# Two levels of a gated scan through four places of the TensorE array, copied out by ScalarE

**Trace summary.** One profiled execution on the slowest core, in us unless ns is written; L12 is line 12 of the kernel. 1 busy time (PEld: TensorE's weight loads), 2 busy tenths in 40 slices (PEclk: granted clock), 3 DMA queues, 4 the chain that ended last, 5 costly groups with the idle time before them and its releaser, 6 DMA issues.

```text
span 1076.7 us, 19206 instructions
## 1 busy us (share of the span) xinstructions
PE 1015.5 (94%) x7816; PEld 828.8 (77%) x7816; DVE 547.0 (51%) x745; ACT 445.2 (41%) x808; POOL 450.8 (42%) x368
## 2 busy tenths in 40 slices
PE   2477899999999999999999999999999999999997
PEld 2465677778778777877788888888888888888886
DVE  7965965884686488568736532223222222222221
ACT  3439538544753855375336532122222222222221
POOL 3956962763564476447327422121221212212121
PEclk9569999999999999999999999999999999999999
DMA  9423005003300600220043110010010010000000
GB/s 357 158 72 145 1 2 216 31 2 124 122 1 2 216 30 2 82 107 2 2 177 131 45 39 22 1 59 1 1 59 1 1 59 1 30 1 1 30 1 29
DMA packets 17367, 63.52 MB, mean 59 GB/s; under 512 B 1920, under 2 KB 2176, under 8 KB 16512
## 3 DMA queue, kind: packets, MB, share of 16 engines
q1 hardware_dynamic: 17280, 62.30, 15.8%
HBM read 52.85 MB, written 9.44 MB: 58 GB/s over the span
## 4 chain that ended last, share of the span: by engine, by line
PE 83%; issue 5%; DVE 5%; ACT 3%; POOL 3%; DMA 1%; SPq 0%; POOLq 0%; ACTq 0%; DVEq 0%
PE acc L445 10%; PE acc L447 10%; PE acc L446 10%; PE bank L473 7%; PE bank L471 7%; PE bank L472 7%; PE hid L431 6%; PE bank L344 5%; PE hid L432 5%; PE hid L433 5%; DVE scores L748 3%; PE hid L473 2%; PE hid L472 2%; PE hid L471 2%; PE bank L376 2%
## 5 line engine op out<-in xcount | busy, mean ns | idle before, releaser
L939 POOL TENSOR_TENSOR g_lo<-prod,g_hi 128x512 fp32r<-128x512 f32 x72 | 93.1, 1293 | 347.4 <-ACT g_hi L650 347.4
L932 POOL TENSOR_TENSOR g_lo<-act_tmp,g_hi 128x512 fp32r<-128x512 f32 x96 | 140.5, 1463 | 188.8 <-ACT g_hi L611 188.8
L837 DVE TENSOR_TENSOR sig<-sig,bank 128x512 f32<-128x512 f32 x72 | 49.6, 688 | 275.9 <-ACT sig L644 275.9
L748 DVE COPY_PREDICATED scores<-mask,bank 64x512 f32<-64x512 int32 x144 | 134.2, 932 | 28.4 <-PE bank L344 26.6
L650 ACT CAST g_hi<-prod 128x512 fp32r<-128x512 f32 x72 | 44.9, 624 | 247.6 <-PE acc L447 247.6
L892 POOL TENSOR_TENSOR keys<-keys,gates 128x512 f32<-128x512 f32 x82 | 110.2, 1343 | 44.1 <-PE bank L344 32.7
L611 ACT CAST g_hi<-act_tmp 128x512 fp32r<-128x512 f32 x96 | 59.6, 621 | 164.1 <-DVE act_tmp L825 164.1
L344 PEld LDWEIGHTS bank<-right_q,keys 128*64 128x64 f32 x2304 | 81.0, 150 | 58.8 <-issue 54.6
L344 PE MATMUL bank<-right_q,keys 128*64 128x64 f32 x2304 | 91.0, 238 | 36.0 <-ACT right_q L546 28.1
L445 PE MATMUL acc<-g_hi,wout_hi 128*128 128x512 f32 x288 | 117.0, 406 | 8.0 <-POOL g_lo L932 8.0
L431 PE MATMUL hid<-x_hi,win_hi 128*128 128x512 f32 x288 | 119.0, 413 | 4.0 <-DVE act_tmp L825 4.0
(11 more groups left out here) (80 smaller groups left out, 1851.6 us busy)
## 6 DMA issues: line engine op xcount, KB each, us to landing
gates<-in_f_dram SPq DMA_DIRECT2D x12, 512.0 KB, 5.3
queries<-in_q_dram SPq DMA_DIRECT2D x12, 512.0 KB, 5.4
keys<-in_k_dram SPq DMA_DIRECT2D x12, 512.0 KB, 4.7
values<-in_v_tok_dram SPq DMA_DIRECT2D x6, 1024.0 KB, 8.8
q_tok<-in_q_tok_dram SPq DMA_DIRECT2D x12, 384.0 KB, 8.6
k_tok<-in_k_tok_dram SPq DMA_DIRECT2D x12, 384.0 KB, 9.0
x_dram<-x_out SPq DMA_DIRECT2D x6, 768.0 KB, 3.9
x_raw<-x_dram SPq DMA_DIRECT2D x6, 768.0 KB, 5.5
```

The lines of the kernel that those rows point to most:

```text
L748: last = dve.copy_predicated(o, level_mask(li, half), t[rows(half), :].rearrange("p (x b r) -> p x b r", x=BP, r=m))
L932: pool.tensor_tensor(g_lo[:, c % RING, :], act_tmp[:, 2 + c % 2, :], g_hi[:, c % RING, :].bitcast(F32), ALU.subtract).then_inc(g_lo_done, 1)
```

**Old kernel.**

- median of 3 runs: 1078.5 us
- the profiled execution: 1078.47 us, span 1076.7 us
- busy over the span: PE 94%, VectorE 51%, ScalarE 41%, GpSimd 42%
- 27 to 80 us (unit 0's levels, little MLP work): PE 31.41 us, VectorE 43.03, ScalarE 23.11, GpSimd 39.13 of 53; granted clock 0.61
- 80 to 190 us: PE 99.04 us of 110; granted clock 0.98
- 300 to 405 us (one unit of the first MLP, with a unit of the scan): PE 103.99 us, VectorE 76.78, ScalarE 57.82, GpSimd 60.69 of 105; clock 1.00

**Computes.**

```
# 4 batches, 8 heads, 768 tokens, head width 48, all float32
f = 1.0 / (1.0 + np.exp(-f_logit))
for t in range(S):
    state = f[:, :, t, :, None] * state + np.einsum('bhd,bhe->bhde', k[:, :, t], v[:, :, t])
    y[:, :, t] = np.einsum('bhd,bhde->bhe', q[:, :, t], state)
x = y by tokens                      # 3072 x 384
h = x @ w_in                         # 384 -> 2048
g = where(h >= 1, h, where(h <= -1, 0, (h + 1) ** 2 / 4))
x = g @ w_out                        # 2048 -> 384
g = x @ w_gate; val = x @ w_val      # 384 -> 1536
out = (g * sigmoid(g) * val) @ w_out # 1536 -> 384
```

**Change tried.** The level of 32 and the last level are no longer steps of two groups. `whole` does the level of 32 for all 16 pairs in one bank: the weights are the 32 left keys of each half, and the results go into four places of 32 rows. `last_level` takes keys of one head (64 rows) as weights and the queries themselves, without `right_q`, so each of its matmuls is a 64 x 64 place with 64 columns; it fills two banks in one visit. Both are copied out by ScalarE. The scaling of queries and keys after them stands in one half-chunk each (`scale`, `turn`). The mask of level 32 and a wait of the merge on the scaled queries are gone.

```diff
-STEPS = 2 * NL
+SCALES = 2 * NL
+COPIES = 2 * (NL - 1)
+STEPS = 2 * (NL - 2)
+WHOLE0 = STEPS
+LAST0 = WHOLE0 + 1
+Y0 = LAST0 + 2
-DVE_A_UNIT, ACT_A_UNIT = STEPS + 2, B
+DVE_A_UNIT, ACT_A_UNIT = STEPS + 2, 3 + B
-USUAL = Plan(own=(-9, -8), diag=(-8, -7), place=(-6, -5, -4, -3), sigmoid=(-2, -1), gated=(-1, 0),
-             step=(1, 3, 5, 7, 8, 9, 10, 12, 13, 14, 15, 17, 18, 19), last_merge=21,
...
+def usual(step, whole, last, y, **others):
+    after = (whole, whole, last, last)
+    p = Plan(own=(-9, -8), diag=(-8, -7), place=(-6, -5, -4, -3), sigmoid=(-2, -1), gated=(-1, 0),
+             copy=tuple(h - 1 for h in step + (whole, whole)), step=step, take=tuple(h + 1 for h in step),
+             scale=step + after, turn=step + after, whole=whole, whole_take=whole + 1, last=last, last_take=last + 1,
...
+USUAL = usual((1, 3, 5, 7, 8, 9, 10, 12, 13, 14), 16, 18, 21)
+SECOND = usual((6, 8, 9, 10, 11, 12, 13, 14, 16, 17), 19, 21, 23, place=(0, 2, 3, 4), sigmoid=(3, 4), gated=(4, 5))
...
-                else:
-                    last = pe.matmul(of(a, s)[rows(x % 2), x // 2 * P:(x // 2 + 1) * P], keys[:, bp, 0:HALF],
-                                     right_q[:, bp].rearrange("p s e t -> p (s e t)"), start=True, stop=True)
...
+        def whole(a):
+            free(a, WHOLE0)
+            pe.wait_ge(q_copied, (a + 1) * COPIES)
+            pe.wait_ge(k_scaled, a * SCALES + STEPS)
+            for x in range(BP):
+                for half in range(2):
+                    q = 2 * half + x % 2
+                    last = pe.matmul(of(a, WHOLE0)[Q * q:Q * (q + 1), x // 2 * R:(x // 2 + 1) * R],
+                                     keys[:, x, half * HALF:half * HALF + Q],
+                                     right_q[:, x, half].rearrange("p e t -> p (e t)"), start=True, stop=True)
+            last.then_inc(filled, 1)
+
+        def last_level(a):
+            for e in range(2):
+                free(a, LAST0 + e)
+            pe.wait_ge(q_scaled, a * SCALED_A_UNIT + SCALES)
+            pe.wait_ge(k_scaled, a * SCALES + SCALES - 2)
+            for x in range(BP):
+                for e in range(2):
+                    last = pe.matmul(of(a, LAST0 + e)[rows(x % 2), x // 2 * HALF:(x // 2 + 1) * HALF],
+                                     keys[rows(e), x, 0:HALF], queries[rows(e), x, HALF:P], start=True, stop=True)
+            last.then_inc(filled, 2)
...
+        def take_whole(a):
+            act.wait_ge(filled, fill(a, LAST0))
+            act.wait_ge(dve_took, a * DVE_A_UNIT + STEPS)
+            t = bank[fill(a, WHOLE0) % 3]
+            for half in range(2):
+                for par in range(2):
+                    q = 2 * half + par
+                    o = scores[half * HALF:half * HALF + Q, par::2, :, half * HALF + Q:(half + 1) * HALF]
+                    i = t[Q * q:Q * (q + 1), :].rearrange("p (x e t) -> p x e t", e=2, t=Q)
+                    last = act.copy(o, i)
+            last.then_inc(act_took, 1)
+
+        def take_last(a, e):
+            act.wait_ge(filled, fill(a, Y0))
+            act.wait_ge(dve_took, a * DVE_A_UNIT + STEPS)
+            t = bank[fill(a, LAST0 + e) % 3]
+            for par in range(2):
+                last = act.copy(scores[rows(0), par::2, e, HALF:P], t[rows(par), :].rearrange("p (x t) -> p x t", t=HALF))
+            last.then_inc(act_took, 1)
...
-            else:
-                for e in range(2):
-                    o = group(scores, g)[rows(0), e::2, :, HALF:P].rearrange("p x e (s t) -> p x s e t", s=2)
-                    i = t[rows(e), :].rearrange("p (x s e t) -> p x s e t", s=2, e=2, t=HALF // 2)
-                    for x in range(BP // 4):
-                        last = dve.tensor_copy(o[:, x], i[:, x])
...
-            pool.wait_ge(filled, fill(a, s + 1))
+            if s < STEPS:
+                pool.wait_ge(filled, fill(a, s + 1))
+            else:
+                pool.wait_ge(filled, fill(a, LAST0 if s < COPIES else Y0))
...
-            pool.wait_ge(q_scaled, a * SCALED_A_UNIT + 2 + s + 1)
```

More of the change, by code:

```diff
@@ L33 @@
 PIECE = 2 * DM
-Y0 = STEPS
+WHOLE0 = STEPS
+LAST0 = WHOLE0 + 1
+Y0 = LAST0 + 2
 TK0 = Y0 + B
@@ L41 @@
 FILLS = KV0 + 2
-LAST_FILLS = STEPS + B
-DVE_A_UNIT, ACT_A_UNIT = STEPS + 2, B
-SCALED_A_UNIT = 2 + STEPS
+LAST_FILLS = TK0
+DVE_A_UNIT, ACT_A_UNIT = STEPS + 2, 3 + B
+SCALED_A_UNIT = 2 + SCALES
 HS = 32
 H_FIRST = -9
-Plan = namedtuple("Plan", "own diag place sigmoid gated step last_merge y y_out tk tk_out kv state state_place")
-USUAL = Plan(own=(-9, -8), diag=(-8, -7), place=(-6, -5, -4, -3), sigmoid=(-2, -1), gated=(-1, 0),
-             step=(1, 3, 5, 7, 8, 9, 10, 12, 13, 14, 15, 17, 18, 19), last_merge=21,
[L54 to L59, removed]
+Plan = namedtuple("Plan", "own diag place sigmoid gated copy step take scale turn whole whole_take last last_take "
+                          "decay y y_out tk tk_out kv state state_place")
+def usual(step, whole, last, y, **others):
[3 more added lines that the diff above has]
+             scale=step + after, turn=step + after, whole=whole, whole_take=whole + 1, last=last, last_take=last + 1,
+             decay=y, y=(y, y, y + 1, y + 1), y_out=(y, y + 1, y + 1, y + 2), tk=(y + 2, y + 2, y + 3, y + 3),
+             tk_out=(y + 3, y + 3, y + 4, y + 4), kv=y + 4, state=y + 5, state_place=y + 6)
+    return p._replace(**others)
+USUAL = usual((1, 3, 5, 7, 8, 9, 10, 12, 13, 14), 16, 18, 21)
+SECOND = usual((6, 8, 9, 10, 11, 12, 13, 14, 16, 17), 19, 21, 23, place=(0, 2, 3, 4), sigmoid=(3, 4), gated=(4, 5))
 FIRST = USUAL._replace(diag=(-3, -2), sigmoid=(-3, -2), gated=(-3, -2))
@@ L65, with placed @@
 Q = P // 4
-def steps_at(a, h):
-    return [s for s in range(STEPS) if PLANS[a].step[s] == h]
+def placed(places, h):
+    return [i for i, p in enumerate(places) if p == h]
 def turns(m, h):
@@ L89, in merges @@
 def merges(a, s):
-    return sum(STEPS if 0 < b < UNITS - 1 else STEPS - 2 for b in range(a)) + s
+    return sum(SCALES if 0 < b < UNITS - 1 else SCALES - 2 for b in range(a)) + s
 def build(nc, f, q, k, qt, kt, v, w_in, w_out, w_gate, w_val, w2_out, masks, ident, x1, out):
@@ L145, in build @@
     eye = att("eye", [P, P])
-    mask = att("mask", [P, (NL - 1) * HALF // 2], I32)
+    mask = att("mask", [P, (NL - 2) * HALF // 2], I32)
     diag = att("diag", [P, BP * 2])
@@ L290, in _ @@
         sp.wait_ge(filled, fill(UNITS - 1, LAST_FILLS))
-        sp.wait_ge(dve_took, (UNITS - 1) * DVE_A_UNIT + STEPS)
         for i in range(WBN):
@@ L321, in free @@
                 pe.wait_ge(dve_took, a * DVE_A_UNIT + j + 1)
+            elif j < Y0:
+                pe.wait_ge(act_took, a * ACT_A_UNIT + j - WHOLE0 + 1)
             elif j < TK0:
@@ L324, in free @@
             elif j < KV0:
-                pe.wait_ge(act_took, a * ACT_A_UNIT + j - TK0 + 1)
+                pe.wait_ge(act_took, a * ACT_A_UNIT + 3 + j - TK0 + 1)
             else:
@@ L334, in level @@
             free(a, s)
-            pe.wait_ge(q_copied, a * STEPS + s + 1)
+            pe.wait_ge(q_copied, a * COPIES + s + 1)
             if li:
-                pe.wait_ge(k_scaled, a * STEPS + s - 1)
+                pe.wait_ge(k_scaled, a * SCALES + s - 1)
             else:
@@ L341, in level @@
                 bp = g * BP // 2 + x
[L342 to L346, removed]
-                else:
-                    last = pe.matmul(of(a, s)[rows(x % 2), x // 2 * P:(x // 2 + 1) * P], keys[:, bp, 0:HALF],
-                                     right_q[:, bp].rearrange("p s e t -> p (s e t)"), start=True, stop=True)
-            last.then_inc(filled, 1)
+                for half in range(2):
+                    last = pe.matmul(of(a, s)[rows(half), x * R:(x + 1) * R],
+                                     keys[:, bp, half * HALF:(half + 1) * HALF],
+                                     right_q[:, bp, half].rearrange("p e t -> p (e t)"), start=True, stop=True)
+            last.then_inc(filled, 1)
+        def whole(a):
[19 more added lines that the diff above has]
+            last.then_inc(filled, 2)
         def outputs(a, b):
@@ L354, in outputs @@
             free(a, i)
-            pe.wait_ge(dve_took, a * DVE_A_UNIT + STEPS - 1 + b // 2)
             if b == 0:
+                pe.wait_ge(dve_took, a * DVE_A_UNIT + STEPS)
+                pe.wait_ge(act_took, a * ACT_A_UNIT + 3)
                 pe.wait_ge(v_in, 16 * (a + 1))
@@ L386, in turn_keys @@
             free(a, i)
-            pe.wait_ge(k_scaled, a * STEPS + STEPS - 1 + b // 2)
+            pe.wait_ge(k_scaled, a * SCALES + SCALES - 1 + b // 2)
             for p in range(PAIRS):
@@ L394, in key_values @@
             free(a, i)
-            pe.wait_ge(act_took, a * ACT_A_UNIT + 2 * (g + 1))
+            pe.wait_ge(act_took, a * ACT_A_UNIT + 3 + 2 * (g + 1))
             for x in range(BP // 2):
@@ L404, in attention @@
         def attention(a, h):
-            for s in steps_at(a, h):
+            for s in placed(PLANS[a].step, h):
                 level(a, s)
```

(84 more changed lines are left out.)

**Outcome.** New time over old: 0.9893, so faster.

The changed kernel takes 1066.54 us (median of 5 runs, 1066.25 to 1067.88) where the one before took 1078.5 (5 runs, 1077.99 to 1079.05): ratio 0.9893, 95% interval 0.988 to 0.9907, that is 12 us less. The forecast was 1074.5 us in a range of 1070 to 1079.5.

What follows compares the result with a forecast made beforehand. The prediction took TensorE to bound the kernel wherever units 2 to 5 run, and a chain of waits mostly through VectorE before about 80 us. Sum: 1078.5 - 3.3 - 1.0 + 0.3 = 1074.5 us, range 1070 to 1079.5.

Steps and rivals of the forecast that it cites:

- the price of a new matmul: Both levels, each unit: 64 and 64 quarter-array matmuls with 64 moving columns at 33 to 36 ns, 2.2 us + 2.2 us.
- The old price: Both levels before the change, each unit: 64 matmuls at 38.7 ns and 32 at 77.6 ns, 2.5 us + 2.5 us.
- 3.3 us for six units: TensorE's stream: shorter matmul time in both levels gives back about 0.55 us a unit, 3.3 us for six.
- 1.0 us net for unit 0: Start: VectorE's copies of both levels leave the chain and outputs come one exchange earlier, against added ScalarE copies; 1 us gained.
- four ScalarE copies: Start, unit 0: the chain gets four copies of 0.63 us after the last level in place of VectorE's.
- VectorE's relief in the steady part: Outside the start: VectorE loses four predicated and sixteen small copies a unit, ScalarE gets 2.5 us more; priced at zero.
- The bunched scalings: Each unit: GpSimd's two scalings stand together ahead of a split for the second matmul, some 0.1 us a unit.
- its way to a slower kernel: Each unit: grouped GpSimd scalings or ScalarE copies delay a split; TensorE waits 1 to 1.5 us, kernel near 1081; slower 0.10.

**Why the prediction was wrong.**

The direction and the mechanism were right: TensorE's stream became shorter. The size was wrong, and the time of 1066.5 us lies below the range of 1070 to 1079.5.

**The main cause of the 12 us.** Matmuls of 64 moving columns that go in turn to four places of the array took 18 ns each, busy time over count, where the forecast had 33 to 36. The two levels took 2.3 us of TensorE's time a unit instead of 4.5, and TensorE bounds five of the six units. A second, smaller part came at the start, where VectorE no longer copies the two levels out.

**The step that failed: the price of a new matmul.** The forecast took 33 to 36 ns for each of the 128 instructions a unit, because the matmuls of the states, in four places of 32 rows with 128 moving columns, take 35.4 ns (17.0 us over 480). It read this as a floor. It is the throughput for 128 columns, and with 64 the time halves: 35.4 / 2 = 17.7 ns, and the steady rows after the change show 1.2 us and 1.1 us over 64, 19 and 17 ns. The rows of the kernel before held this scaling: in its two places, 64 columns took 38.7 ns (84.4 us over 2183) and 128 columns 77.6 ns (14.9 over 192), twice as much. The old price was off too, by less and the other way: the forecast had 5.0 us for the two levels, from rows that include unit 0 at a granted clock of 0.61, where the steady part at 1.00 shows 4.5. So a unit gave back 2.2 us of TensorE's time where 0.55 us was forecast, and where the forecast had 3.3 us for six units, the stretches of the five units beside the first MLP became 10.1 us shorter, with a new wait already taken off.

**That it is the concurrency is shown, not argued.** With the same matmuls in another order, neighbours alternating between two places, the two levels cost 3.7 us a unit and the kernel 1074.4 us; with neighbours in the same place 6.6 us and 1093.5 us, 15 us slower than before the change. Four, two and one places give 18, 29 and 52 ns an instruction. The Trainium skill, TensorEngine Tiling (Array Packing), section Key Properties, says that different tiles can load weights and multiply in parallel; the trace agrees, with 1.2 us for 64 in four places against 3.4 in one. Shape alone does not win it: with neighbours in one place the new quarter-array form takes 6.6 us, the old form, whose neighbours alternate between two places, 4.5.

**What of a unit is not the order.** With the new wait removed a steady unit is 2.5 us shorter than before the change (93.51 against 96.05 us). Going from two places to four gives 1.45 of that. The other 1.1 us goes with the form and with the grouping: each of the two levels now interrupts the MLP's stream once and not twice. No run separates the two. An estimate from TensorE's timeline: going into such a visit and out of it the starts stand 0.32 and 0.34 us apart instead of 0.23, about 0.2 us a visit, so 0.4 us for two visits fewer.

**The start.** The forecast had 1.0 us net for unit 0. In the profiled executions its outputs began 2.0 us earlier (67.37 to 65.35 us), and the first matmul into `hid` (the hidden layer of the first MLP) 2.5 us earlier. But the granted clock over 25 to 80 us was 0.63 before and 0.84 after. An execution of the same instructions with 0.63 won 0.8 and 1.8 us at these two points, so the forecast's 1.0 was nearer than it first looks. VectorE is the narrow engine there, and it counts which engine copies: with the eight copies given back to VectorE alone, four places kept, the outputs began at 68.91 us and the kernel took 1071.8 us, 5.2 us more than with ScalarE; in the traces 5.55 of the 6.2 us between the spans stand before the first finished unit. The copies themselves are 2.8 us of this; besides, TensorE's granted clock was 0.66 from 97 to 102 us there and 1.00 with ScalarE, and no run shows apart what that cost. The forecast counted four ScalarE copies as added to the chain, but they run beside VectorE's two scalings (62.32 to 65.21 us), which end last. Before about 80 us the engines' overlap decides, not the sum.

**VectorE's relief in the steady part** was priced at zero. That held: with VectorE copying, a steady unit took 94.62 us instead of 94.46.

**The bunched scalings.** After the change VectorE scales the queries of both groups back to back, and GpSimd the keys. The forecast named those on GpSimd, at 0.1 us a unit, and as its way to a slower kernel at 1 to 1.5 us. Together they cost 0.95 us in each of three units, and VectorE's showed first: its two scalings (2.16 us) stand ahead of the maximum, VectorE's last step on a chunk of the hidden layer, which the matmuls of the chunk after the next need. With VectorE's two moved behind it, that wait (0.6 us) went, and one of 0.68 us on GpSimd's low part of the hidden layer came in its place; the kernel took 1067.2 us. With both engines' scalings moved in units 2 to 5 the new waits were gone and the kernel took 1064.0 us, ratio 0.9863 to the kernel before. So the mechanism was there as named, behind another of the same size.

**The sum with the measured terms**, at the same granted clock at the start: 1.8 us up to the first matmul into `hid`, 2.7 from there to the first finished unit, 4.9 in three steady units (1.6 each, that is 2.5 less the bunched scalings' 0.95), 2.4 in the last one, which shows no new wait: 11.8 us. The profiled spans differ by 12.7; the rest, 0.8 us, is what two executions of the same instructions differ by up to the first finished unit.

**What to carry to other kernels.**

Price a small matmul by busy time over count for the same number of moving columns, and scale by the columns before calling a number a floor. Then look at the order: in these runs places of the array overlapped only when neighbouring instructions went to different ones. When two groups of side work are put together in one slot, look at each in-order engine for what stands behind them, and expect that taking one such wait away can show the next. A wait that a row shows can cost more than its idle time; compare the starts with those of an undisturbed stretch. In a part where several engines take turns, count which work runs beside the chain, not how much of it there is, and compare the granted clocks before calling a difference there the change's.

**What the runs showed of the hardware.**

In these runs the number of moving columns and the alternation set the price, hardly the split of rows and columns: 128 x 32 places (four columns of places) and 64 x 64 places (two by two) cost 1.1 and 1.2 us for 64 float32 instructions of 64 columns, 1.8 and 1.9 in pairs, 3.2 and 3.4 alone. ScalarE copied 64 rows of 512 out of PSUM in 0.58 us, VectorE in 0.69. The Trainium skill, TensorEngine Tiling (Array Packing), section PSUM Bottleneck, says that after a fourfold speedup of TensorE the copy out of PSUM may become the bottleneck. With VectorE copying this showed only at the start, where the outputs waited 6.79 us, 2.8 of them the copies; in the steady part no wait of TensorE names a copy of these levels.
